# Attention followed by two feed-forward stages in one kernel: row sums inverted out of PSUM, first feed-forward input split during the last pair, and another opening

## The edit

Three things change together.

1. Row sums. Before, VectorE adds 1e-9 to a pair's row sums and inverts them (128x9), TensorE transposes the result, and VectorE copies it out of PSUM. After, TensorE transposes the raw row sums, and VectorE adds 1e-9 in PSUM and inverts from PSUM into `inv_rows` (9x128).
2. First feed-forward input. Before, ScalarE rounds the first weights and `x_f`, and VectorE subtracts, behind the last tile. After, GpSimd does all four operations in the last pair, from its fifth tile on (the areas `k_mix` and `q_own` share the place of `x_h`), and the loads are issued in the last pair.
3. Opening. q is loaded ahead of k, and k in two parts; VectorE and ScalarE share the split, the first three query tiles first; the swap of these tiles is done by a second set of transposes instead of a DMA; the rounds of transposes come in another order, into more PSUM banks, and the first scores stand after four of the nine; the embedding's normalisation moves behind the first maximum, and the exponential's table is loaded ahead; the second pair's k and the first v are split by GpSimd after VectorE has finished with q, instead of by VectorE.

```diff
+    def split_first(self, eng, ops):
+
+        raw, high, rest = self.split(0, 0)
+        eng.wait_ge(self.x_loaded, 16)
+        ops.tensor_copy(self.x_h[:, :, :], self.x_f[:, :, :]).then_inc(self.x_high, 1)
+        eng.wait_ge(self.loaded[0][0], 16)
+        ops.tensor_copy(high, raw).then_inc(self.high[0], 1)
+        eng.wait_ge(self.x_high, 1)
+        ops.tensor_tensor(self.x_l[:, :, :], self.x_f[:, :, :], self.x_h[:, :, :], ALU.subtract).then_inc(self.x_split, 1)
+        eng.wait_ge(self.high[0], 1)
+        ops.tensor_tensor(rest, raw, high, ALU.subtract).then_inc(self.rest[0], 1)
...
+        FIRST_ROUNDS = [0, 3, 4, 5, 1, 2, 6, 7, 8]
+        FIRST_Q = 6
+
+        def first_bank(u):
+
+            if u in (3, 6):
+                return sc[:, 3 * 512:3 * 512 + RC]
+            if u in (4, 7):
+                return sc[:, 4 * 512:4 * 512 + RC]
+            return {0: tp[0], 1: tp[0], 2: tp[1], 5: out_ps, 8: tp[0]}[u][:, 0:RC]
...
+                if last and par:
+                    sp.wait_ge(x_stored, 16 * H // 2)
+                    loads.load_x(sp, 0)
+                    sp.wait_ge(kq_split, PAIRS - 1)
+                    for c in range(2):
+                        loads.load_w(sp, c)
...
-            load_kq(0, 0)
-            sp.dma_start(emb, expert_emb[:, :]).then_inc(emb_loaded, 16)
-            sp.dma_start(norm[:, 4:5], tau[0:1, 0:1].broadcast_to([E, 1])).then_inc(emb_loaded, 16)
-            load_kq(1, 1)
+            sp.dma_start(q_raw[0][:, :, :], q_v[0]).then_inc(first_q_loaded[0], 16)
+            for h in range(2):
+                sp.dma_start(k_raw[0][:, h, :], k_v[h]).then_inc(first_k_loaded[h], 16)
+            sp.dma_start(q_raw[1][:, :, :], q_v[1]).then_inc(first_q_loaded[1], 16)
+            sp.dma_start(k_raw[1][:, :, :], k_v[2:4, :, :].rearrange("h p n -> p h n")).then_inc(kq_loaded[1], 16)
             load_v(0, 0)
             sp.wait_ge(zeroed, 1)
             sp.dma_start(y_dram[NO_ROW:NO_ROW + 1, :], zero_row).then_inc(zero_stored, 16)
-            swap(0, 0)
+            swap(0, 0, True)
             sp.wait_ge(emb_ready, 1)
             sp.dma_start(emb_dram[:, :], emb_n).then_inc(emb_stored, 16)
+            two_pairs(sp, pair)
+
             sp.wait_ge(emb_stored, 16)
-            sp.wait_ge(eT_ready, 1)
-            two_pairs(sp, pair)
-
-            sp.wait_ge(kq_split, PAIRS)
-            for c in range(2):
-                loads.load_w(sp, c)
-            sp.wait_ge(x_stored, 16 * H // 2)
-            loads.load_x(sp, 0)
...
+                if last and par:
+                    pool.wait_ge(scores_ready, 9 * i + MIX + 1)
+                    loads.split_first(pool, nc.gpsimd)
...
+            pool.wait_ge(first_q_split, 4)
+            split_second_k(pool, nc.gpsimd)
+            split_v(pool, nc.gpsimd, 0, 0)
...
+            def first_high_k(h):
+                act.wait_ge(first_k_loaded[h], 16)
+                nc.scalar.activation(k_hl[0][:, h, :, 0:D], k_raw[0][:, h, :].rearrange("p (j d) -> p j d", d=D), ACT.Copy).then_inc(first_k_high, 1)
+
+            def round_q(par, of, tiles):
+                nc.scalar.activation(q_hl[par][:, tiles, 0:D], of[:, tiles, :], ACT.Copy, scale=SCALE).then_inc(first_q_rounded, 1)
+
+            act.dma_start(emb, expert_emb[:, :]).then_inc(emb_loaded, 16)
+            act.dma_start(norm[:, 4:5], tau[0:1, 0:1].broadcast_to([E, 1])).then_inc(tau_loaded, 16)
             act.wait_ge(squared, 1)
             nc.scalar.activation(norm[:, 1:2], norm[:, 0:1], ACT.Sqrt).then_inc(rooted, 1)
-            for u in range(9):
-                copy_kq(0, u, tp[u % 2][:, 0:RC], 0)
+            act.wait_ge(rooted, 1)
+            nc.scalar.activation(norm[:, 6:7], norm[:, 1:2], ACT.Exp, scale=-1.0)
+            act.wait_ge(first_summed, 1)
+            nc.scalar.activation(q_turned[:, :, D:2 * D], q_sum[:, FIRST_TILES, :], ACT.Copy, scale=SCALE).then_inc(first_high, 1)
+            first_high_k(0)
+            first_copy(0, 0)
+            act.wait_ge(turned, 1)
+            nc.scalar.activation(qTs[0][:, 0:RC], tp[1][:, 0:RC], ACT.Copy).then_inc(turned_copied, 1)
+            first_high_k(1)
+            for n in (1, 2, 3):
+                first_copy(n, FIRST_ROUNDS[n])
+            act.wait_ge(first_summed, 2)
+            round_q(0, q_sum, OTHER_TILES)
+            act.wait_ge(first_summed, 3)
+            round_q(1, second_q_sum, slice(0, TILES))
+            for n in range(4, 9):
+                first_copy(n, FIRST_ROUNDS[n])
             copy_kq(1, 0, tp[1][:, 0:RC], 1)
             two_pairs(act, pair)
             for r in range(3):
                 high(9 * PAIRS - 1, PAIRS - 1, TILES - 1, 1, r, False)
             copy_low(4 * PAIRS - 2, 2)
-            loads.round_w(act, 0, 0)
-            loads.round_x(act, 0)
             copy_low(4 * PAIRS - 1, 3)
...
-            split_kq(dve, nc.vector, 0, 0)
-            dve.wait_ge(rooted, 1)
-            nc.vector.tensor_scalar(norm[:, 2:3], norm[:, 1:2], 1e-6, None, ALU.add).then_inc(emb_step, 1)
-            dve.wait_ge(emb_step, 1)
-            nc.vector.reciprocal(norm[:, 3:4], norm[:, 2:3]).then_inc(emb_step, 1)
-            nc.vector.reciprocal(norm[:, 5:6], norm[:, 4:5]).then_inc(emb_step, 1)
-            dve.wait_ge(emb_step, 3)
-            nc.vector.tensor_scalar(emb_n, emb, norm[:, 3:4], norm[:, 5:6], ALU.mult, ALU.mult).then_inc(emb_ready, 1)
-            split_kq(dve, nc.vector, 1, 1)
-            split_v(dve, nc.vector, 0, 0)
-            dve.wait_ge(eT_ready, 1)
-            nc.vector.tensor_copy(emb_T[:, :, :], out_ps[:, 0:DC * E].rearrange("p (c e) -> p c e", e=E)).then_inc(emb_copied, 1)
+            V = nc.vector
+
+            def sum_q(par, to, tiles):
+
+                dve.wait_ge(first_q_loaded[par], 16)
+                V.tensor_tensor(to[:, tiles, :], q_raw[par][:, tiles, 0:D], q_raw[par][:, tiles, D:2 * D], ALU.add).then_inc(first_summed, 1)
+
+            def rest_q(par, of, tiles):
+                V.scalar_tensor_tensor(q_hl[par][:, tiles, D:2 * D], of[:, tiles, :], SCALE, q_hl[par][:, tiles, 0:D], ALU.mult, ALU.subtract).then_inc(first_q_split, 1)
+
+            def split_first_k(h):
+                dve.wait_ge(first_k_high, h + 1)
+                V.tensor_tensor(k_hl[0][:, h, :, D:2 * D], k_raw[0][:, h, :].rearrange("p (j d) -> p j d", d=D), k_hl[0][:, h, :, 0:D],
+                                ALU.subtract).then_inc(first_k_split, 1)
+
+            def normalise_emb():
+                dve.wait_ge(rooted, 1)
+                dve.wait_ge(tau_loaded, 16)
+                V.tensor_scalar(norm[:, 2:3], norm[:, 1:2], 1e-6, None, ALU.add).then_inc(emb_step, 1)
+                dve.wait_ge(emb_step, 1)
+                V.reciprocal(norm[:, 3:4], norm[:, 2:3]).then_inc(emb_step, 1)
+                V.reciprocal(norm[:, 5:6], norm[:, 4:5]).then_inc(emb_step, 1)
+                dve.wait_ge(emb_step, 3)
+                V.tensor_scalar(emb_n, emb, norm[:, 3:4], norm[:, 5:6], ALU.mult, ALU.mult).then_inc(emb_ready, 1)
+
+            def copy_emb():
+                dve.wait_ge(eT_ready, 1)
+                V.tensor_copy(emb_T[:, :, :], out_ps[:, 0:DC * E].rearrange("p (c e) -> p c e", e=E)).then_inc(emb_copied, 1)
+
+            dve.wait_ge(emb_loaded, 16)
+            V.scalar_tensor_tensor(emb_sq, emb, 1.0, emb, ALU.mult, ALU.mult, accum_out=norm[:, 0:1]).then_inc(squared, 1)
+            sum_q(0, q_sum, FIRST_TILES)
+            dve.wait_ge(first_summed, 1)
+            V.tensor_scalar(q_hl[0][:, FIRST_TILES, 0:D], q_sum[:, FIRST_TILES, :], SCALE, None, ALU.mult).then_inc(first_q_high, 1)
+            dve.wait_ge(first_q_high, 1)
+            rest_q(0, q_sum, FIRST_TILES)
+            dve.wait_ge(first_q_split, 1)
+            V.tensor_copy(q_turned[:, :, 0:D], q_hl[0][:, FIRST_TILES, D:2 * D]).then_inc(first_q_split, 1)
+            sum_q(0, q_sum, OTHER_TILES)
+            split_first_k(0)
+            sum_q(1, second_q_sum, slice(0, TILES))
+            split_first_k(1)
+            dve.wait_ge(first_q_rounded, 1)
+            rest_q(0, q_sum, OTHER_TILES)
+            dve.wait_ge(first_q_rounded, 2)
+            rest_q(1, second_q_sum, slice(0, TILES))
...
-            def invert(i, par):
-
-                dve.wait_ge(exp_done, 9 * i + 9)
-                nc.vector.tensor_scalar(row_den[:, :], row_sum[par][:, :], 1e-9, None, ALU.add).then_inc(den_ready, 1)
-                dve.wait_ge(den_ready, i + 1)
-                nc.vector.reciprocal(row_inv[:, :], row_den[:, :]).then_inc(inv_ready, 1)
-
-            def copy_inv(i, av):
+            def invert(i, av):
+
+                sums = out_ps[0:TILES, INV_AT:INV_AT + P]
                 dve.wait_ge(av_done, av)
+                nc.vector.tensor_scalar(sums, sums, 1e-9, None, ALU.add).then_inc(den_ready, 1)
                 if not (isinstance(i, int) and i < 1):
                     dve.wait_ge(inv_stored, 16 * i)
```

(170 more changed lines are left out.)

4 lines of the change are left out of this document (1 added, 3 removed).

## The computation

```python
# attention: batch 4, heads 8, sequence 1152, head size 64; queries are averaged in pairs (576 per head)
q_pool = q.reshape(B, H, S // 2, 2, D).mean(axis=3)
scores = matmul(q_pool, k.transpose(0, 1, 3, 2)) / sqrt(D)
scores = scores - max(scores, axis=-1, keepdims=True)
attn = exp(scores)
attn = attn / (sum(attn, axis=-1, keepdims=True) + 1e-09)
x = matmul(attn, v)                       # laid out as 2304 tokens x 512
# feed-forward: w_in 512 x 2048, w_out 2048 x 512
h = x @ w_in
x = where(h > 0, h, exp(minimum(h, 0)) - 1) @ w_out
# experts: 8, each 512 x 1024 x 512
xn = x / (norm(x) + 1e-06); en = expert_emb / (norm(expert_emb) + 1e-06)
logits = xn @ en.T / tau                  # the largest picks the expert, its softmax weight is the gate
out[mask] = gate_w[mask] * (maximum(x[mask] @ w1[e], 0) @ w2[e])
```

## Baseline

| | |
|---|---|
| median of 3 runs | 1249.25 us (1248.76 to 1251.26) |
| profiled execution | 1250.59 us, its span 1248.8 us |
| PE busy | 1206.5 us (97%) |
| DVE, ACT, POOL busy | 869.1 us (70%), 684.8 us (55%), 413.6 us (33%) |
| granted TensorE clock, whole span | 0.996 of full speed |
| first feed-forward matmul | 561.44 us |
| PE waits for other engines from 20 to 545 us | 7.4 us in all |

### Profiler output for the unedited kernel

The page is one execution under the profiler, slowest core; times in us unless marked ns, Lnnn a source line. Parts: engine busy times, 40 slices in busy tenths (PEclk is TensorE's granted clock), DMA queues, the critical chain, the costliest instruction groups (busy, mean ns, idle before and its releaser), DMA issues.

```text
span 1248.8 us, 23756 instructions
## 1 busy us (share of the span) xinstructions
PE 1206.5 (97%) x7169; PEld 1064.1 (85%) x7170; DVE 869.1 (70%) x1870; ACT 684.8 (55%) x1349; POOL 413.6 (33%) x321
## 2 busy tenths in 40 slices
PE   5999999999999999979999999999999999999998
PEld 4888888888889888869989898989888778888886
DVE  6898888888888888866475666666597665252254
ACT  5888888888888888865332222222244434242144
POOL 0434444444444333003222222222234244242244
PEclk9999999999999999999999999999999999999999
DMA  7333333444444443135310101010042353232140
GB/s 209 101 94 99 107 114 111 112 122 118 117 122 122 122 122 85 45 113 188 126 52 1 50 0 50 0 50 0 0 161 100 112 177 119 96 120 94 50 165 30
DMA packets 70209, 117.92 MB, mean 94 GB/s; under 512 B 6896, under 2 KB 36736, under 8 KB 70162
## 3 DMA queue, kind: packets, MB, share of 16 engines
q1 hardware_dynamic: 66050, 106.84, 28.6%
q0 software_dynamic: 4112, 10.50, 2.6%
HBM read 79.19 MB, written 15.84 MB: 76 GB/s over the span
## 4 chain that ended last, share of the span: by engine, by line
PE 50%; DVE 2%; DMA 1%; issue 1%; POOL 0%; ACT 0%; DVEq 0%; SPq 0%; POOLq 0%
PE y_ps L1641 16%; PE hid L1626 15%; PE y_ps L1706 8%; PE hid L1700 8%; PE y_ps L1692 1%; PE hid L1672 1%; DVE we_parts L906 1%; DMA rs_dram<-inv_rows 0%; POOL g_l L1140 0%; DMA x_rows<-y_dram,in_ids 0%; DMA inv_bc<-rs_dram 0%; PE log_ps L1685 0%; DVE wo L134 0%; DVEq L1034 0%; DVE o_sb L1482 0%
## 5 line engine op out<-in xcount | busy, mean ns | idle before, releaser
L512 DVE TENSOR_TENSOR pT_l<-tp,pT_h 128x512 fp32r<-128x512 f32 (+1 forms) x432 | 230.7, 553 | 54.4 <-ACT pT_h L425 49.4
L425 ACT ACTIVATE pT_h<-tp 128x512 fp32r<-128x512 f32 (+1 forms) x432 | 206.4, 494 | 80.0 <-PE tp L648 73.6
L648 PE MATMUL tp<-ident,prob 128*128 128x128 f32 x1296 | 211.5, 280 | 8.9 <-DVE pT_l L512 5.2
L1140 POOL TENSOR_TENSOR g_l<-g_f,g_h 128x384 fp32r<-128x384 f32 x96 | 103.1, 1074 | 310.2 <-ACT g_h L1198 310.1
L1229 ACT ACTIVATE ex<-hid 128x384 f32<-128x384 f32 x96 | 47.2, 492 | 266.3 <-PE hid L1626 266.3
L1626 PE MATMUL hid<-x_h,wi 128*128 128x384 f32 x672 | 186.9, 339 | 0.0
L1641 PE MATMUL y_ps<-wo,g_h 128*128 128x512 f32 x576 | 180.6, 395 | 2.0 <-POOL g_l L1140 1.3
L463 ACT ACTIVATE prob<-sc,neg_max 128x1152 f32<-128x1152 f32 x144 | 176.0, 1222 | 3.5 <-DVE negated L553 3.5
L518 DVE TENSOR_REDUCE own_max<-sc 128x1 f32<-128x1024 f32 x144 | 175.1, 1216 | 3.7 <-PE sc L609 2.5
L634 PE MATMUL out_ps<-pT_h,v_hl 128*128 128x256 f32 (+1 forms) x576 | 172.8, 315 | 1.2 <-DVE x_raw L528 1.1
L648 PEld LDWEIGHTS tp<-ident,prob 128*128 128x128 f32 x1296 | 141.9, 141 | 27.6 <-issue 21.7
(11 more groups left out here) (254 smaller groups left out, 2151.6 us busy)
## 6 DMA issues: line engine op xcount, KB each, us to landing
we_raw<-in_moe_w_dram SPq DMA_DIRECT2D x48, 512.0 KB, 4.1
qTs<-qT SPq DMA_DIRECT2D x32, 320.0 KB, 5.2
stage_k<-in_k_dram SPq DMA_DIRECT2D x16, 576.0 KB, 4.6
stage_q<-in_q_dram SPq DMA_DIRECT2D x16, 576.0 KB, 6.1
v_raw<-in_v_dram SPq DMA_DIRECT2D x16, 576.0 KB, 7.7
k_mix<-kT SPq DMA_DIRECT2D x32, 288.0 KB, 3.3
y_dram<-y_sb SPq DMA_DIRECT2D x7, 768.0 KB, 3.6
inv_bc<-rs_dram SPq DMA_DIRECT2D x32, 144.0 KB, 2.9
```

What stands on the lines that cost most here:

```text
L425: nc.scalar.activation(pT_h[:, j:j + n, at:at + P], bank(odd, r)[:, 0:n * P].rearrange("p (j n) -> p j n", n=P), ACT.Copy).then_inc(high_d ...
L512: nc.vector.tensor_tensor(pT_l[:, j:j + n, at:at + P], bank(odd, r)[:, 0:n * P].rearrange("p (j n) -> p j n", n=P), pT_h[:, j:j + n, at:at ...
L648: last = nc.tensor.transpose(bank(buf, r)[:, n * P:(n + 1) * P], prob[buf][:, j * P:(j + 1) * P], ident[:, :])
L1140: nc.gpsimd.tensor_tensor(g_l[:, b, :], g_f[:, b, :], g_h[:, b, :], ALU.subtract).then_inc(g_split, 1)
```

## Expected

The prediction took TensorE to bound the steady tiles, busy 10.00 of 10 us. Savings of 6.5 (opening) + 3.6 (gap) + 1.4 (clock) = 11.5 us took 1249.25 to 1237.7 us, range 1233.5 to 1242.0.

## On the chip

The kernel needs nearly the same time, 0.49% less.

The kernel after takes 1243.81 us (1243.60 to 1245.03, 5 runs) beside 1249.87 us (1248.76 to 1256.28, 5 runs) for the kernel before on the same chip: ratio 0.9951, 95% interval 0.9935 to 0.9967. It is 0.5% faster, and the time lies above the predicted range of 1233.5 to 1242.0 us. The profiled span is 1243.3 us instead of 1248.8; the profiled execution of the kernel after (1245.03 us) is the slowest of its five.

The account below looks back on a forecast made before the run.

Parts of the forecast that it names:

- The opening: Before the first exponential: q loaded first and scores after four transpose rounds start it at about 15.3 instead of 22.58, 7.3 us.
- The 0.8 us set aside for the embedding's normalisation: In the first tiles: embedding work moving there costs 0.8 us, leaving 6.5 us of the 7.3 us gained at the start.
- The gap ahead of the feed-forward: Before the feed-forward's first matmul: x split earlier by GpSimd cuts TensorE's idle from 5.50 to about 1.9 us, 3.6 saved.
- The clock: At the feed-forward's start: full clock holds in most cases after a 1.9 us gap, worth up to 1.9 us, counted 1.4.
- The row sums: In the steady tiles: TensorE is the bound and VectorE has slack, so changing the inversion is worth 0.
- The prediction's strongest counter-case: In the first pairs: GpSimd's added work delays transposes and slows VectorE, about 1252 us; slower by over 0.2% given 0.03.

## Review

### Why the prediction was wrong

The forecast was 1237.7 us (1233.5 to 1242.0), and 1243.81 us came out. The main cause is the new inversion of the row sums: counted at nothing, it cost 6.3 us net in the tile steps of the pairs (10.3 lost, 4.1 won). Term by term:

**The opening, right.** It was to bring the first exponential from 22.58 to about 15.3 us; it came at 15.10, 7.48 us earlier. Two small errors cancel in that: the first scores started at 10.03 us and not at about 11, and ScalarE then stood idle for 1.88 us, which the forecast did not have. The 0.8 us set aside for the embedding's normalisation never showed: the second exponential is still 7.45 us ahead. So the term brought 1.0 us more than the 6.5 counted.

**The gap ahead of the feed-forward, right to 0.4 us.** Forecast 1.9 us idle, measured 2.30: the reciprocal out of PSUM takes 0.95 us and stands in that gap. With the old inversion put back the gap was 1.35 us.

**The clock, right in the profiled execution, but its gain was not seen in the end.** The granted clock was to hold over the shorter gap, worth 1.4 us. It held: 1.00 behind 2.30 us of idleness, where it was 0.50 behind 5.50. By the exponential of the feed-forward's fifth chunk that had added 1.3 us. Then TensorE waited 2.35 us for `g_l`, the rest part of the feed-forward's activations (before: 0.17 us). GpSimd was late with it, since it was still scaling the attention's last pair; it had waited 3.42 us for the broadcast of the inverses, and the scaling then took 2.47 us. With the old inversion put back the same scaling took 1.43 us and the wait was 1.05 us. In the profiled executions the feed-forward's last exponential came 0.72 us later, counted from the first feed-forward matmul: -0.7 for the 1.4 forecast. Behind it 1.85 us were won that nobody forecast, and why is open. With only this split put back behind the last tile, the kernel took 5.4 us more than the kernel after by the medians and 6.1 by the ratios, beside 5.0 forecast for gap and clock together; only 4.1 of them arise up to the feed-forward's last exponential in the traces, and the rest lies in the same unexplained stretch.

**The row sums, wrong, and this term is as large as the whole miss.** The step that failed is the claim that nothing in the row sums was worth time, since TensorE is busy 10.00 of 10 us and VectorE has slack, 8.56 of 10, and one operation less per pair: counted 0, measured -6.3 us. The errors of the other terms (+1.0, -0.4, -2.1, and +1.85 behind the feed-forward) happen to cancel to 0.3 us; that is luck. The -6.3 us are the sum of two terms:

- *Lost, 10.3 us.* The inverses are the same 1152 numbers, but the kernel before takes them on 128 partitions, 9 each, in 0.22 us, and the kernel after on 9 partitions, 128 each, in 0.94 us. With the 0.28 us addition that is 0.95 us more per pair than the 0.27 us copy, in a tile where VectorE also adds a product (`x_raw`), which frees a PSUM bank, and subtracts two parts of `pT_l`, the rest of the transposed probabilities, and TensorE waits for both. From 20 to 545 us TensorE's weight loads waited 7.0 us for the bank and 4.0 us for `pT_l` ahead of k's transposes; in the kernel before these are none and 3.2. The step between two exponentials there went from 3.85 to 4.54 us, in every pair but the first. A busy share of 8.56 in 10 us leaves about 0.5 us in a step of 3.6 us even on average, less than the 0.95 us added; in this tile 0.69 of the 0.95 us went into the step.
- *Won, 4.1 us.* The kernel before adds 1e-9 on 128x9 in SBUF. It takes 0.16 to 0.17 us in the three instances without GpSimd at work, but up to 1.69 us with GpSimd's subtraction beside it (median of all 16: 0.69): in all 13 where it meets GpSimd at work it ends within 0.04 us of the end of a GpSimd operation. The new form, out of PSUM, always takes 0.28 us. The prediction had not looked at the spread of this operation's durations.

The Trainium skill, "SBUF — State Buffer", section "Who interferes with whom", says that VectorE and GpSimd share one pair of ports as an exclusive lock, which a `tensor_scalar` in SBUF can need and an operation with at most one SBUF input outside the two-port modes does not. The traces agree for the addition, which is held (1.69 us instead of 0.16). That the reciprocal on the same 128x9 is not, the traces alone show (0.205 to 0.215 us, GpSimd at work beside 14 of 16).

Three runs show the cause, the new inversion. With only the old inversion put back into the kernel after, it took 1236.88 us on a chip where the kernel before takes 1251.22 (ratio 0.9891, interval 0.9865 to 0.9917): within the predicted range. With only the new inversion put into the kernel before, it took 1258.26 us, slower than that kernel's 1251.22 on the same chip (ratio 1.0052, 1.0035 to 1.0069). With the old inversion but without the addition of 1e-9, it took 1232.77 us (ratio 0.9866, 0.9850 to 0.9883), and the step that the held addition had stretched to as much as 4.63 us in the kernel before was 3.46 to 3.49 us in every pair. A second reciprocal in the kernel after, its result unused, lengthened the step by another 0.82 us, so it is the operation's length that counts. With the reciprocal moved behind the addition that frees the PSUM bank, the step was still 4.35 us, so freeing the bank earlier saves 0.19 of the 0.69 us. That the other 0.50 pass through `pT_l` is argued from the waits (those of the weight loads for it rose from 4.0 to 7.2 us); a run with the reciprocal behind the subtractions was not made.

The prediction's strongest counter-case, GpSimd's extra work holding up the first pairs, did not occur: steps outside the two named agree before and after to 0.2 us in their sums.

Open: why some executions have a stretch at half clock behind the feed-forward, with TensorE busy throughout. Four of the eight profiles have it, and in them the part behind takes 0.9 to 2.2 us longer. The stretch may not be the cause: three of the four executions of the kernel after without a profile have a lower mean clock (0.998 or 0.999) and are yet 1.2 us or more faster than the profiled one.

### What to carry to other kernels

Price an operation by the shape it gets, not by the numbers it handles: a reciprocal wants its elements spread over partitions before the transpose, not along them after it. A tuned loop's slack must be read at the tile where the operation stands, from the next instruction that waits for that engine; an average of 8.56 in 10 does not give it. A small operation whose longest instance is ten times its shortest is held by something, and the timeline of the other engines beside it names what.

### What the runs showed of the hardware

- VectorE's reciprocal: 0.215 us for 9 elements per partition in SBUF, 0.945 us for 128 out of PSUM and 0.93 us for 128 in place in SBUF, so, as an estimate, about 6.1 ns for each further element per partition, (0.945 - 0.215) / 119. Copy and addition of a constant on the same 9x128 out of PSUM take 0.27 and 0.28 us. The Trainium skill, "VectorE: DVE Perf Modes", section "First, the fixed hardware budget", says that the reciprocal is an iterative divide with a repeat count of 8. The traces agree in so far as it takes over three times a copy's time on the same 9x128; how often it repeats no run shows.
- A gap of about 2.3 us can go either way for TensorE's clock: 2.30 us left it at 1.00 (2.4 GHz) in the kernel after, 2.32 us ended at 0.50 (1.2 GHz) with the reciprocal moved, and 3.12 us at 0.50 with two reciprocals. Behind 1.35 us it was 1.00 in both runs with the old inversion, with the addition and without it.
- VectorE's 128x9 addition in SBUF, started while GpSimd is at work, ends about 0.03 us behind GpSimd's operation (13 instances of 16). The other way round was seen and not tested: at the start of the feed-forward GpSimd's scaling took 2.47 us when VectorE's subtraction had begun 0.04 us earlier, and 1.43 us in the run with the old inversion, where GpSimd had begun first.
- A table of the matmuls' waits can hide a loss: in the kernel after those for the free bank sum to 1.1 us beside 10.3 us lost at that place. The waits of the weight loads name 7.0 us there and 4.0 us at `pT_l`, and the steps between equal instructions of successive tiles show the whole.
